# Weight folds of a two-layer MoE kernel built in a buffer of their own instead of in the resident weight rings

## The diff under test

The folds no longer use ring chunks 28 to 41. The high part goes to one new buffer, fold_hi (7 chunks, not doubled), and the low part overwrites the stage buffer that the task was loaded into. ScalarE's fold cast therefore waits until both parts of the fold before it are stored, and GpSimd loads the next stage buffer only when the fold that used it is stored, not when its subtraction is done. The first two loads of B's weights, load_b(0) and load_b(1), are issued one task earlier and wait for the folds up to task 23 alone. SyncE waits for the stores of h at another point of step 88, and for all fold stores ahead of the load of the fourth quarter of h.

```diff
--- before.py
+++ after.py
@@ -51,6 +51,10 @@
 FOLDS = {k: i for i, k in enumerate((53, 55, 57, 59, 61, 63, 67, 69, 73, 75, 79, 81, 85, 87))}
 
 
+def is_fold(task):
+    return FOLD1_TASK <= task < C_TASK
+
+
 def parts(base, count):
 
     base %= CHUNKS
@@ -63,9 +67,6 @@
         return parts(SEVEN * task, SEVEN)
     if task < FOLD1_TASK:
         return parts(42 + SEVEN * (task - A2_TASK), SEVEN)
-    if task < C_TASK:
-
-        return parts(28 + SEVEN * (task % 2), SEVEN)
     return parts(14 + SEVEN * (task - C_TASK), SEVEN)
 
 
@@ -136,6 +137,7 @@
         kv_raw = place("kv_raw", O + 35200, [P, K, P])
         kv_hi = place("kv_hi", O + 37248, [P, K, P], f32r)
         kv_lo = place("kv_lo", O + 39296, [P, K, P], f32r)
+        fold_hi = place("fold_hi", O + 33408, [P, SEVEN, CHUNK], f32r)
         t_late = place("t_late", O + 31104, [P, 2, C])
         ATT1, ATT2 = V_HI + 42 * CHUNK * 4, V_LO + 42 * CHUNK * 4
         kv_ring = place("kv_ring", ATT1, [P, 2, 2 * DM])
@@ -431,17 +433,13 @@
                     return fold1_dram[part][:, :, task - FOLD1_TASK, :].rearrange("x p n -> p x n")
                 return fold2_dram[part][:, :, task - FOLD2_TASK, :].rearrange("x p n -> p x n")
 
-            def fold_chunks(ring, task):
-                base = chunk_pieces(task)[0][0]
-                return ring[:, base:base + SEVEN, :].bitcast(f32)
-
             def store_fold_hi(task):
                 sp.wait_ge(v_hi_done, task + 1)
-                sp.dma_start(fold_place(task, 0), fold_chunks(v_hi, task)).then_inc(fold_stored[task % 2], 16)
+                sp.dma_start(fold_place(task, 0), fold_hi[:].bitcast(f32)).then_inc(fold_stored[task % 2], 16)
 
             def store_fold_lo(task):
                 sp.wait_ge(v_ready, task + 1)
-                sp.dma_start(fold_place(task, 1), fold_chunks(v_lo, task)).then_inc(fold_stored[task % 2], 16)
+                sp.dma_start(fold_place(task, 1), stage[:, task % 2, :, :]).then_inc(fold_stored[task % 2], 16)
 
             def load_quarter_h(x):
                 sp.dma_start(hq[x][:], h_dram[J1 * (x // 2):J1 * (x // 2 + 1), :, C * (x % 2):C * (x % 2 + 1)]
@@ -459,10 +457,6 @@
                     load_q(b + 2, 1)
                 elif s == 5 and b + 2 < B:
                     load_q(b + 2, 2)
-                if k == A_STEPS - 8:
-
-                    all_stored(sp, h0_stored, k - 1, 16)
-                    all_stored(sp, h1_stored, k - 1, 16)
                 if k:
                     store_h0(k - 1)
                 if k in FOLDS:
@@ -487,8 +481,12 @@
                     store_fold_lo(FOLD1_TASK + FOLDS[k])
 
                 if k == A_STEPS - 8:
+                    all_stored(sp, h0_stored, k, 16)
+                    all_stored(sp, h1_stored, k, 16)
                     load_quarter_h(0)
                 elif k == A_STEPS - 6:
+                    for i in range(2):
+                        sp.wait_ge(fold_stored[i], 32 * (C_TASK - FOLD1_TASK) // 2)
                     load_quarter_h(3)
                 elif k == A_STEPS - 4:
                     sp.wait_ge(t_ready, SEVEN * A_BLOCKS)
@@ -658,6 +656,9 @@
                 pool.wait_ge(stage_summed, done + 3)
                 nc.gpsimd.tensor_tensor(st[6], st[2], st[5], ALU.subtract).then_inc(stage_summed, 1)
 
+            def fold_is_stored(task):
+                pool.wait_ge(fold_stored[task % 2], 32 * len(range(FOLD1_TASK + task % 2, task + 1, 2)))
+
             def load_factor(drams, quad, first, pieces, loaded):
                 for ring, dram in ((v_hi, drams[0]), (v_lo, drams[1])):
                     for base, at, count in pieces:
@@ -665,9 +666,10 @@
 
             def load_b(i):
 
-                if i < 2:
-                    pool.wait_ge(fold_stored[i], 32 * (C_TASK - FOLD1_TASK) // 2)
-                elif i < 4:
+                if i == 0:
+                    for parity in range(2):
+                        fold_is_stored(C_TASK - 4 + parity)
+                elif 2 <= i < 4:
                     pool.wait_ge(p_done[3], A_STEPS - A_SETS + i - 1)
                 elif i >= 4:
                     pool.wait_ge(p_done[(3, 5, 6)[i - 4]], A_STEPS + min(i - 4, 1))
@@ -695,10 +697,15 @@
                     sum_right(task)
                 else:
                     sum_left(task)
-                if 0 < task < TASKS - 1:
+                if is_fold(task - 1):
+                    fold_is_stored(task - 1)
+                elif 0 < task < TASKS - 1:
                     pool.wait_ge(v_ready, task)
-                if task == C_TASK:
-                    for i in range(B_LOADS):
+                if task == C_TASK - 1:
+                    load_b(0)
+                    load_b(1)
+                elif task == C_TASK:
+                    for i in range(2, B_LOADS):
                         load_b(i)
                 if 0 < task < TASKS - 1:
                     load_task(task + 1)
@@ -710,15 +717,18 @@
         def _(act):
             def split_weights(task):
                 act.wait_ge(stage_summed, 4 * (task + 1))
+                if is_fold(task):
+                    if task == FOLD1_TASK:
+                        act.wait_ge(x_ready, 8 * B)
+                    for earlier in range(max(FOLD1_TASK, task - 2), task):
+                        act.wait_ge(fold_stored[earlier % 2], 32 * len(range(FOLD1_TASK + earlier % 2, earlier + 1, 2)))
+                    nc.scalar.copy(fold_hi[:], stage[:, task % 2, :, :]).then_inc(v_hi_done, 1)
+                    return
 
                 if A2_TASK <= task < A2_TASK + 2:
                     act.wait_ge(x_ready, 8 * B)
                 elif A2_TASK + 2 <= task < FOLD1_TASK:
                     act.wait_ge(p_done[3], A_SETS * (B - 1) + task - A2_TASK - 1)
-                elif FOLD1_TASK <= task < FOLD1_TASK + 2:
-                    act.wait_ge(p_done[3], A_SETS * B)
-                elif FOLD1_TASK <= task < C_TASK:
-                    act.wait_ge(fold_stored[task % 2], 32 * ((task - FOLD1_TASK) // 2))
                 elif C_TASK <= task < C_TASK + 2:
                     act.wait_ge(p_done[3], A_STEPS)
                 elif C_TASK <= task:
@@ -1074,6 +1084,10 @@
 
             def split_weights(task):
                 dve.wait_ge(v_hi_done, task + 1)
+                if is_fold(task):
+                    raw = stage[:, task % 2, :, :]
+                    low(raw.bitcast(f32r), raw, fold_hi[:]).then_inc(v_ready, 1)
+                    return
                 for base, first, count in chunk_pieces(task):
                     done = low(v_lo[:, base:base + count, :], stage[:, task % 2, first:first + count, :],
                                v_hi[:, base:base + count, :])
```

## The program it belongs to

```python
kv = einsum('bhsd,bhse->bhde', k, v); out = einsum('bhsd,bhde->bhse', q, kv)   # 8 x 8 x 576 x 64
x = out / sqrt(mean(out * out) + 1e-6) * g_norm         # to 4608 tokens x 512
y = (sigmoid(x @ w_gate) * (x @ w_val)) @ w_out         # 512 -> 1536 -> 512
h = y @ w_in2                                           # 512 -> 2048
g = where(h >= 1, h, where(h <= -1, 0, (h + 1) ** 2 / 4))
result = g @ w_out2                                     # 2048 -> 512, float32
```

## The kernel as it stood

| | |
|---|---|
| median of three executions | 1707.04 us (1703.2 to 1707.38) |
| profiled execution: its time, its span | 1707.38 us, 1705.6 us |
| TensorE (PE) busy | 1667.6 us, 98% |
| VectorE (DVE), ScalarE (ACT), GpSimd (POOL) busy | 71%, 52%, 12% |
| PE busy in 430 to 530 us, 530 to 640 us (folds) | 98.78 of 100 us, 110.00 of 110 us |
| PE busy in 1280 to 1380 us (C to D) | 81.95 of 100 us |
| fold cast by ACT; fold subtraction by DVE; medians | 1.68 us; 2.03 us |
| one of four GpSimd sums per task, medians | 0.83, 0.74, 0.74, 1.13 us |
| PE matmul of 128x288 | 0.29 us each, one starts every 0.13 us |

### Its profile

The page is one execution under the profiler, slowest core; times in us unless marked ns, Lnnn a source line. Parts: engine busy times, 40 slices in busy tenths (PEclk is TensorE's granted clock), DMA queues, the critical chain, the costliest instruction groups (busy, mean ns, idle before and its releaser), DMA issues. The chain is left out here.

```text
span 1705.6 us, 31915 instructions
## 1 busy us (share of the span) xinstructions
PE 1667.6 (98%) x12552; PEld 1630.6 (96%) x12552; DVE 1214.9 (71%) x1725; ACT 886.7 (52%) x1612; POOL 206.7 (12%) x265
## 2 busy tenths in 40 slices
PE   8999999999999999999999999999997799999999
PEld 6799999999999999999999999999997799999999
DVE  4577767678777775877778877777775567776664
ACT  4566666665555554444445555555553444444442
POOL 2420000014442230200002500000002100000000
PEclk9999999999999999999999999999998999999999
DMA  7444344324685779745334333333439844444450
GB/s 256 130 145 147 127 142 149 116 87 157 226 280 192 246 256 293 242 142 157 120 140 152 148 137 139 127 140 128 156 127 321 262 124 125 141 143 137 124 124 38
DMA packets 229317, 278.91 MB, mean 164 GB/s; under 512 B 33072, under 2 KB 172848, under 8 KB 229168
## 3 DMA queue, kind: packets, MB, share of 16 engines
q1 hardware_dynamic: 217104, 233.35, 41.3%
q0 software_dynamic: 12064, 43.52, 7.8%
HBM read 156.76 MB, written 120.06 MB: 162 GB/s over the span
## 5 line engine op out<-in xcount | busy, mean ns | idle before, releaser
L1510 PE MATMUL x<-t_hi,v_lo 128*128 128x288 f32 x1664 | 496.5, 298 | 14.7 <-ACT c_kept L992 9.9
L1511 PE MATMUL x<-t_lo,v_hi 128*128 128x288 f32 x1664 | 491.2, 295 | 0.0
L1512 PE MATMUL x<-t_hi,v_hi 128*128 128x288 f32 x1664 | 489.9, 294 | 0.0
L1510 PEld LDWEIGHTS x<-t_hi,v_lo 128*128 128x128 f32 x1664 | 312.2, 188 | 20.0 <-ACT c_kept L992 10.7
L1512 PEld LDWEIGHTS x<-t_hi,v_hi 128*128 128x128 f32 x1664 | 313.5, 188 | 0.0
L1511 PEld LDWEIGHTS x<-t_lo,v_hi 128*128 128x128 f32 x1664 | 312.8, 188 | 0.2
L1510 PE MATMUL y<-t_hi,v_lo 128*128 128x288 f32 x832 | 249.1, 299 | 6.0 <-DVE c L1070 1.7
L1511 PE MATMUL y<-t_lo,v_hi 128*128 128x288 f32 x832 | 246.3, 296 | 0.0
L1512 PE MATMUL y<-t_hi,v_hi 128*128 128x288 f32 x832 | 245.8, 295 | 0.0
L1510 PE MATMUL x<-v_hi,t_lo 128*128 128x256 f32 x576 | 164.4, 285 | 6.0 <-DVE t_lo L1067 3.2
L1510 PEld LDWEIGHTS y<-t_hi,v_lo 128*128 128x128 f32 x832 | 156.7, 188 | 11.5 <-DVE c_tile L1070 3.9
(11 more groups left out here) (191 smaller groups left out, 3556.2 us busy)
## 6 DMA issues: line engine op xcount, KB each, us to landing
g_scratch<-c_tile SPq DMA_DIRECT2D x128, 288.0 KB, 2.4
gq<-g_scratch SPq DMA_DIRECT2D x64, 512.0 KB, 6.3
h_scratch<-gate SPq DMA_DIRECT2D x192, 144.0 KB, 2.5
hq<-h_scratch SPq DMA_DIRECT2D x32, 864.0 KB, 5.1
stage<-w_in POOLq DMA_DIRECT2D x68, 256.0 KB, 3.7
kv_ring<-kv_in SPq DMA_DIRECT2D x30, 512.0 KB, 4.4
fold_hi<-v_hi SPq DMA_DIRECT2D x14, 896.0 KB, 4.9
fold_lo<-v_lo SPq DMA_DIRECT2D x14, 896.0 KB, 6.9
```

The source lines that it names most:

```text
L1510: nc.tensor.matmul(dst, s_lo, m_hi, start=start, stop=False, skip_group_check=True)
L1511: nc.tensor.matmul(dst, s_hi, m_lo, start=False, stop=False, skip_group_check=True)
L1512: return nc.tensor.matmul(dst, s_hi, m_hi, start=False, stop=stop, skip_group_check=True)
```

## Timing with the edit

Slower: a run takes 0.93% more time than it did.

| | before | after |
|---|---|---|
| median of six executions | 1707.21 us (1703.2 to 1713.05) | 1723.99 us (1717.74 to 1727.33) |
| ratio after / before, 95% interval | | 1.0093 (1.0069 to 1.0116) |
| span of the profiled execution | 1705.6 us | 1717.6 us |
| PE busy, 430 to 530 us | 98.78 us | 93.62 us |
| PE busy, 530 to 640 us | 110.00 us | 108.28 us |

The change made the kernel slower by 0.9%, about 16 us (the two medians lie 16.8 us apart; the ratio is worked out over two more executions of the changed kernel). TensorE loses its time in two stretches: where the folds are made, and behind the last fold, up to the end of stage A. Three milestones of ScalarE separate them: the first fold cast, the last one, and the first copy of a product of B (`y_kept`).

What follows compares the result with a forecast made beforehand. The prediction took TensorE, busy for 98% of the span, to bound the kernel. It summed 9 x 0.2 + 4 x 0.4 = 3 us lost, less 1 us won, to 1709 us, with a range of 1703 to 1720 us.

Steps and rivals of the forecast that it cites:

- within 0.3%: Whole kernel: time stays within 0.3% of before, with 1709 us (0.1% more) forecast; chance 0.61.
- What bounds the kernel, and that no work goes away: Whole kernel: TensorE bounds it, busy for 98% of the span; no matmul, cast, subtraction or byte is taken away.
- The first wait: ScalarE's fold casts: nine wait 0 to 1 us for the previous fold's low store, landing in about 5.3 us; 9 x 0.2 us lost.
- Half a microsecond of slack behind a late cast: TensorE in the folds: about half a microsecond of slack where ACT and VectorE feed it behind a late cast.
- The second wait: Stage load, started after the low store lands: about four casts, folds three to six, 0 to 1 us late; 4 x 0.4 us lost.
- A credit of 1 us between A and B: Step from stage A to B: B's first weights arrive earlier, winning at most 1 us of TensorE's 2.2 us idle.
- The other side: Folds: nine casts 1.5 us late, stage chain slips, TensorE stops 1 to 1.5 us each, 1719 us; slower had chance 0.35.

## Looking back

### Why the kernel became slower, and where the prediction went wrong

The kernel takes 1723.99 us after the change and 1707.21 before, a ratio of 1.0093; forecast were 1709 us, a range of 1703 to 1720, and "within 0.3%" as the likeliest case. The time lies outside the range.

**The main cause** is the wait that the single buffer brought: a fold's ScalarE cast may not start until both parts of the fold before it are stored to DRAM. ScalarE stood 13.4 us for such stores, in six of the fourteen folds, and TensorE, compared matmul by matmul with the trace of before, lost 11.3 us in the folds. This wait put by itself into the kernel before gave a ratio of 1.0086. Cutting it in the changed kernel to what the buffer needs, the high part's store, brought 1.0093 down to 1.0056, and, with the second cause undone as well, 1.0061 down to 1.0025. That is about 0.37% or 6 us of the 16. It saves less than the wait costs alone, since another wait comes out once it is gone: one cast then waits 4.0 us for GpSimd's sums of the stage buffer. The low part doesn't lie in the new buffer at all, so the wait for its store protected nothing that the cast writes.

**The second cause** lies behind the last fold. The first 3 MB of B's weights are loaded one task earlier, and SyncE's wait for the stores of h moved behind two more of them. With both undone in the changed kernel the ratio fell from 1.0093 to 1.0061, with the cast's wait also cut from 1.0056 to 1.0025: 0.3%, about 5 us. Either of the two alone does harm: with the cast's wait cut, only the early loads kept gave 1.0046, only SyncE's wait kept 1.0060; SyncE's wait alone in the kernel before 1.0039. (The interval of 1.0046, from 1.0031 to 1.0061, overlaps that of 1.0025, but the trace is plain: the stretch behind the folds takes 66.0 us with the early loads and 58.7 without.) In each of these, loads reach the DMA engines ahead of 144 KB stores of h; VectorE waits 5.7 to 7.4 us for one of them before it may overwrite `gate`, and TensorE then waits 3.8 to 5.6 us. In the changed kernel as it was, VectorE waited 2.7 and 2.3 us and TensorE 1.0 and 2.0 us, its granted clock was 0.61 from 665 to 667 us, and the matmuls behind came 5.0 us later.

**What remains** with both undone, 1.0025 (1.0010 to 1.0040), is about 4 us. Its trace shows one cast waiting 2.9 us for stage sums, as the late reload of the stage buffers would do it, another 0.9 us late behind a high store that took 10.2 us, and a stretch of the folds 2.8 us longer. But the late reload alone in the kernel before gave 1.0006 (0.9989 to 1.0023), so its share isn't settled, and the intervals are too wide to settle the exact sizes of the other two parts.

Point by point:

- *What bounds the kernel, and that no work goes away*: right. PE's busy time is 1667.6 and 1668.7 us.
- *The first wait: nine casts late by 0 to 1 us for the low store of the fold before, charged with 0.2 us of TensorE each, 1.8 us in all*: the mechanism was right, and this term is the step that failed. The casts were late by 1.5 us in the mean, 13.4 us in all, and TensorE lost 11.4 us at them. The low store was to land in about 5.3 us, since the stage load no longer runs beside it. In the mean of the nine pairs of folds that stand two steps apart it got faster, from 7.6 to 6.8 us, but the mean hides two cases. In six pairs SyncE's queue issues a load of x of 1152 KB 5.6 to 6.5 us ahead of the low store, which then takes 7.3 to 8.8 us before the change and 6.6 to 9.6 us after it; in the other three it takes 5.3 to 6.4 and 4.2 to 4.9 us. The six are exactly those whose cast was late. The forecast took the stage load out of the way and left the load of x out; no run moved that load, so that it is the reason is read from the order of the traces and not tested. The 6.9 us used for "before" was a median over all fourteen folds, between the two cases. Late ones cost, early ones give nothing back.
- *Half a microsecond of slack behind a late cast*: about right at five of the six, with 0.4 us. At the latest one a cast delayed by 3.82 us cost TensorE 3.75 us, of which its pause was 2.96.
- *The second wait, for the stage buffers: four casts up to 1 us late, charged with 0.4 us of TensorE each*: right in kind and place, but for one cast, which waited 3 to 4 us once the cast's own wait was gone. The sum of the two waits, 9 x 0.2 + 4 x 0.4, is 3.4 us and was put down as 3.
- *A credit of 1 us between A and B, where B's first weights arrive earlier*: wrong in sign. TensorE's idle time at the very end of A stayed as it was, 2.2 us. The credit was read from the consumers' side, whether B's weights arrive late, and they did not. What the earlier loads collide with was not asked, and SyncE's moved wait was put at nothing without a reason; the two cost about 5 us. Before the change, B's first four loads of 768 KB were issued in pairs, 4 and 16 us after the last fold's cast began; after it, all four within 1.8 us. The DMA engines had little room there. Before the change they are 93% busy from 631 to 647 us, and the column before the last of this windows row has them at 96% behind that:
```profile
640.00:680.00 40.00, 40.00 (x302) 39.98 (x301) 22.75 (x47) 18.19 (x42) 3.17 (x6) 1.00 0.96 306
```
- *The other side, 1719 us with nine casts 1.5 us late and TensorE stopped for 1 to 1.5 us each time*: this is nearly what happened in the folds, 11.3 us against the 12 of that case, though not by the late stage sums it also named; the 5 us behind them were in neither forecast, and with them it comes to 1724 us.

The Trainium skill, "DMA: Bandwidth & Descriptors", section "Issuing engines are not separate DMA queues", says that transfers started by different engines run on the same 16 DMA engines and interleave. The traces agree: in the kernel before with SyncE's wait moved, 144 KB stores of h issued just behind loads of GpSimd and SyncE took 9.3 to 10.5 us, against a median of 2.5 us.

### What to carry to other kernels

When a double buffer becomes a single one, price the new wait by the distribution of the transfer's landing times at exactly the issues that gate it, not by their median over all, and let the consumer wait only for the transfer that reads the buffer being overwritten. If the landing times fall into two groups, look for the large transfer ahead of the slow ones. Before moving a load earlier, look at the DMA engines' share in the stretch it moves into, and at the small stores whose landing frees a buffer on the way to TensorE. A SyncE wait moved by two stores cost no less here than 3 MB of loads moved earlier, since it decides what is in front of what.

### What the runs showed of the hardware that was not expected

- A TensorE pause of 3.8 us costs more than itself. In the kernel before with only SyncE's wait moved, PE stopped until 657.1 us, and its granted clock was 0.50 from 660 to 662 us, the lower of its levels (1.2 of 2.4 GHz), and full again from 664 us. From 657.1 to 664 us PE had 32 matmuls under way; in 6.9 us of the kernel before, 647 to 653.9 us, it had 53. The 21 that are missing, at 0.133 us each, are 2.8 us on top of the pause. The pause and the clock make 6.6 of the 7.0 us by which that stretch is longer.
- A pause of nearly the same length does not always do this. In the changed kernel the pause of 2.96 us near 501 us left the clock at 1.00, while two pauses of 1.03 and 2.04 us near 658 and 662 us were followed by 0.61 from 665 to 667 us. With the cast's wait cut to the high store there is a pause of 2.83 us before 481 us, and the clock is 1.00 from 481 to 484 us; with B's loads late as well, the same pause is 2.82 us, and the clock is 0.52 from 479 to 482 us. The Trainium skill, "TensorE: Matmul & The Clock Gate", section "What's actually happening", puts it as "the default state is throttled, and activity releases the throttle"; the rows agree with it in that the clock fell after pauses and came back while matmuls ran.
- In the changed kernel the 896 KB fold stores took from 4.2 us up to 13.9 us to land. The two slowest, 13.9 and 12.9 us, are those of the last fold, issued at 643.1 and 646.8 us beside and behind the early loads of B.
